# Two expert tiles' up products moved into the dense layer's tail

**Profiler page.** One profiled execution on the slowest core, in us unless ns is written; L12 is line 12 of the kernel. 1 busy time (PEld: TensorE's weight loads), 2 busy tenths in 40 slices (PEclk: granted clock), 3 DMA queues, 4 the chain that ended last, 5 costly groups with the idle time before them and its releaser, 6 DMA issues. The chain is left out here.

```text
span 1663.2 us, 36700 instructions
## 1 busy us (share of the span) xinstructions
PE 1626.7 (98%) x12835; PEld 1368.6 (82%) x12836; DVE 998.3 (60%) x1902; ACT 718.8 (43%) x1648; POOL 456.0 (27%) x580
## 2 busy tenths in 40 slices
PE   7999999999999999999999999998999999999996
PEld 6988989778888888888888888887788888888885
DVE  4666666577777777877777777765533223323331
ACT  6878888644444444444444444332211111111111
POOL 2323233342423333232423233301211212212121
PEclk9999999999999999999999999999999999999999
DMA  5555555354545353553535353323521151107500
GB/s 174 189 203 174 196 193 177 135 203 169 188 136 194 135 187 134 155 174 133 189 133 196 133 191 140 105 105 114 197 84 38 46 221 58 45 33 276 209 31 18
DMA packets 82834, 241.63 MB, mean 145 GB/s; under 512 B 16065, under 2 KB 16450, under 8 KB 77392
## 3 DMA queue, kind: packets, MB, share of 16 engines
q1 hardware_dynamic: 72400, 212.29, 36.6%
q0 software_dynamic: 10368, 28.53, 5.2%
HBM read 144.28 MB, written 98.65 MB: 146 GB/s over the span
## 5 line engine op out<-in xcount | busy, mean ns | idle before, releaser
L941 PE MATMUL ps_y<-weights,g_hi 128*128 128x512 f32 x1152 | 355.6, 390 | 4.1 <-DVE g_lo L1227 4.1
L824 POOL TENSOR_TENSOR e_split<-e_split 128x512 fp32r<-128x512 f32 x128 | 165.0, 1289 | 452.6 <-ACT e_split L1057 452.6
L941 PEld LDWEIGHTS ps_y<-weights,g_hi 128*128 128x128 f32 x1152 | 215.6, 188 | 51.6 <-DVE g_lo L1227 7.3
L1051 ACT ACTIVATE angle<-angle,half_pi 128x512 f32<-128x512 f32 x144 | 104.4, 725 | 305.4 <-DVE angle L1247 305.4
L941 PE MATMUL ps_y<-weights,g_lo 128*128 128x512 f32 x576 | 224.3, 389 | 0.0
L925 PE MATMUL ps_h<-x_hi,weights 128*128 128x512 f32 x640 | 213.4, 394 | 0.0
L1538 PE MATMUL ps_out<-weights,t_hi 128*128 (+1 forms) x624 | 196.6, 396 | 2.0 <-DVE t_lo L1723 2.0
L925 PE MATMUL ps_h<-x_odd,weights 128*128 128x512 f32 x768 | 187.5, 393 | 0.0
L1522 PE MATMUL ps_hid<-weights,r_hi 128*128 (+1 forms) x624 | 172.4, 398 | 2.0 <-DVE r_lo L1694 1.5
L925 PEld LDWEIGHTS ps_h<-x_odd,weights 128*128 128x128 f32 x768 | 142.4, 188 | 29.0
L1235 DVE TENSOR_SCALAR turns<-turns 128x512 f32<-128x512 f32 x144 | 75.2, 523 | 142.1 <-ACT turns L1035 133.9
(11 more groups left out here) (218 smaller groups left out, 2970.4 us busy)
## 6 DMA issues: line engine op xcount, KB each, us to landing
expert_weights_split<-e_split SPq DMA_DIRECT2D x128, 512.0 KB, 2.7
weights<-expert_weights_split SPq DMA_DIRECT2D x40, 1024.0 KB, 6.4
e_split<-in_moe_w SPq DMA_DIRECT2D x128, 256.0 KB, 2.7
vv<-in_v_pad SPq DMA_DIRECT2D x32, 640.0 KB, 4.4
place<-in_qk_t SPq DMA_DIRECT2D x16, 576.0 KB, 5.8
qk<-in_qk_t SPq DMA_DIRECT2D x16, 576.0 KB, 6.1
x_transposed<-room POOLq DMA_DIRECT2D x32, 288.0 KB, 5.1
x_rows<-place SPq DMA_DIRECT2D x9, 1024.0 KB, 5.8
```

The costliest lines, as they stand in the source:

```text
L824: nc.gpsimd.tensor_tensor(e_split[f % 2][:, 1, :], e_split[f % 2][:, 1, :].bitcast(F32), e_split[f % 2][:, 0, :].bitcast(F32), ALU.subtrac ...
L941: ins = nc.tensor.matmul(ps_y[j][:, :], x, wout_s[:, f, s, :], start=(f == 0 and n == 0), stop=(f == FT - 1 and n == 2))
L1051: nc.scalar.activation(angle[f % 2][:, :], angle[f % 2][:, :], ACT.Sin, bias=half_pi[:, 0:1], scale=-1.0).then_inc(cos_done, 1)
```

**Timings so far.**

| what | value |
|---|---|
| time, median of 3 runs (lowest, highest) | 1664.37 us (1663.49, 1665.06) |
| the profiled execution: its time, its span | 1664.86 us, 1663.2 us |
| TensorE matmul busy, over the span | 1626.7 us, 98% |
| VectorE, ScalarE, GpSimd busy | 998.3, 718.8, 456.0 us |
| TensorE busy in 1152 to 1156, 1156 to 1160, 1160 to 1164, 1164 to 1168 us | 2.75, 3.40, 2.00, 2.50 of 4 us each |
| granted TensorE clock in the same stretches | 1.00, 0.66, 0.50, 0.50 |
| the same from 1168 to 1172, from 1172 to 1176 | 0.63, 1.00 |

**Task.**

```python
x = attention(q, k, v, w_phi)            # 4608 rows of 512
h = x @ w_in                             # 512 x 2048
x = (h * np.cos(h)) @ w_out              # 2048 x 512
logits = x @ w_gate + modality_bias[modality_id]
e_idx = np.argmax(logits, axis=1)        # one of 8 experts
gate_w = softmax(logits)[arange(N), e_idx]
for e in range(8):
    mask = e_idx == e
    h = np.maximum(x[mask] @ w1[e], 0.0) # up, 512 x 1024
    out[mask] = gate_w[mask, None] * (h @ w2[e])   # down, 1024 x 512
```

**Change tried.** The rows of tiles 0 and 1 are transposed and split, and multiplied with the up weights, in the first program block: tile 0's transposes ahead of the last output products, the first half of its up products behind them, the second half behind the transposes of the last x2 block, tile 1's up products behind the logits. The fetch of tile 2's rows goes there too. The buffers for this move: the row parts into the dense layer's x_lo, the up products stay in PSUM banks across the boundary. In the second block the steps of tiles 0 and 1 are written out in a new order (`first`); the lists are turned behind tile 2's up products instead of tile 1's, and tile 3's rows are transposed behind tile 1's down products instead of ahead of them.

```diff
+            ps_r, ps_hid = ps_h[0], ps_h[1:3]
+            tail_banks = [ps_t] + ps_y[1:BT]
...
 (GpSimd, dense block)
+                    pool.wait_ge(rT_done, 1)
+                    pool.wait_ge(likely_done, 1)
+                    nc.gpsimd.indirect_dma_start(rows[0], None, x2_dram,
+                                                 bass.IndirectOffsetOnAxis(ap=fetch[:, 2:3], axis=0),
...
 (TensorE, dense block)
                             outputs(i, FT - 2)
+                            transpose_rows(0)
                             outputs(i, FT - 1, last=True)
...
+                    pe.wait_ge(g_done, FT * NBLK)
+                    up_products(0, range(0, KD // 2))
                     pe.wait_ge(placed, NBLK)
-                    pe.wait_ge(g_done, FT * NBLK)
-                    for j in range(BT):
-                        pe.wait_ge((x2_act, x2_dve)[j % 2], 2 * (NBLK - 1) + j // 2 + 1)
-                        for c in range(KD):
...
+                    for done in (x2_act, x2_dve):
+                        pe.wait_ge(done, 2 * NBLK)
+                    for c in range(KD):
+                        for j in range(BT):
+                            ins = nc.tensor.transpose(tail_banks[c][:, j * P:(j + 1) * P], x2[:, j, c * P:(c + 1) * P], ident[:, :])
+                        ins.then_inc(x2T_done, 1)
+                    up_products(0, range(KD // 2, KD))
+                    transpose_rows(1)
...
                     ins.then_inc(logits_turned, 1)
+                    up_products(1, range(KD))
...
 (ScalarE, dense block)
+                    rows_high(0)
...
+                    act.wait_ge(up_done, 1)
+                    act.wait_ge(x2_stored, 16 * (NBLK + 1))
+                    nc.scalar.activation(hid[:, 0:512], ps_hid[0][:, :], ACT.Relu).then_inc(relu_act, 1)
+                    rows_high(1)
...
 (VectorE, dense block)
+                    rows_low(0)
...
+                    dve.wait_ge(up_done, 1)
+                    dve.wait_ge(x2_stored, 16 * (NBLK + 1))
+                    nc.vector.tensor_scalar(hid[:, 512:FE], ps_hid[1][:, :], 0.0, None, ALU.max).then_inc(relu_dve, 1)
+                    rows_low(1)
                     choose(NBLK, tail=True)
                     count(NBLK)
...
 (expert block, all engines)
-                body(0, 0, None)
-                between()
-                body(1, 1, 0)
+                first()
                 body(2, 0, 1)
...
 (GpSimd)
+                    def first():
+                        store_rows(0)
+                        pool.wait_ge(slots_done, 1)
+                        fetch_rows(3, 1)
...
 (TensorE, in body; EARLY is 3)
+                        late = isinstance(t, int) and t == EARLY - 1
+                        if late:
+                            turn_lists()
+                        elif t is not None:
+                            transpose_rows(t + 1, 1 - odd)
+                        if d is not None:
+                            down_products(d, e_down, w_down)
+                        if late:
+                            transpose_rows(t + 1, 1 - odd)
                         if t is not None:
-                            transpose_rows(t + 1, 1 - odd)
...
+                            transpose_hidden(t)
...
+                    def first():
+                        transpose_hidden(0)
+                        transpose_rows(2, 0)
+                        down_products(0, *weights(0))
+                        transpose_hidden(1)
...
 (ScalarE)
+                    def first():
+                        turned_high(0)
+                        hidden_relu(1)
+                        rows_high(2, 0)
+                        turned_high(1)
...
 (VectorE)
-                    last_rows()
-                    rows_low(0)
-                    choose_lists()
-                    weigh(0, 0)
-                    dve.wait_ge(x2_stored, 16 * (NBLK + 1))
-                    tile_loop(dve, body, between=make_plan)
+                    def first():
+                        last_rows()
+                        turned_low(0)
+                        hidden_relu(1)
+                        rows_low(2)
+                        weigh(0, 0)
+                        choose_lists()
+                        weigh(1, 1)
+                        scale_result(0, 0)
+                        weigh(2, 0)
+                        turned_low(1)
+                        make_plan()
```

More of the change, by code:

```diff
@@ L145, in attention_then_two_moe_layers @@
         w_ready = [new_sem(f"w_ready{i}") for i in range(2)]
+        rT_done = new_sem("rT_done")
+        rhi_done = new_sem("rhi_done")
+        rlo_done = new_sem("rlo_done")
+        up_done = new_sem("up_done")
+        relu_act = new_sem("relu_act")
+        relu_dve = new_sem("relu_dve")
+        likely_done = new_sem("likely_done")
         PARTS = 8
@@ L571, in attention_then_two_moe_layers @@
             top4 = sb("top4", [P, BT])
-            apart = sb("apart", [P, 472])
+            likely_rows = sb("likely_rows", [P, 2, NE])
+            apart = sb("apart", [P, 456])
             x_lo = [sb("x_lo0", [P, KD, BLK], F32R), x_odd[:, 1, :, :]]
@@ L580, in attention_then_two_moe_layers @@
             x2 = place[:, :].rearrange("p (j d) -> p j d", j=BT)
+            r_hi, r_lo = (x_lo[0][:, n, :].rearrange("p (c r) -> p c r", r=P) for n in range(2))
+            likely = [likely_rows[:, n, :] for n in range(2)]
+            hid = place[:, DM:DM + FE]
             x2_flat = logitsT
@@ L872, in _ @@
                             first_rows()
+                    pool.wait_ge(rT_done, 1)
+                    pool.wait_ge(likely_done, 1)
+                    nc.gpsimd.indirect_dma_start(rows[0], None, x2_dram,
+                                                 bass.IndirectOffsetOnAxis(ap=fetch[:, 2:3], axis=0),
+                                                 bounds_check=pool.to_reg(ROWS - 1), oob_is_err=False).then_inc(fetched[0], 16)
                 @block.tensor
@@ L974, in body, with transpose_rows, up_products @@
                             outputs(i, FT - 2)
+                            transpose_rows(0)
                             outputs(i, FT - 1, last=True)
+                    def transpose_rows(t):
+                        if t == 0:
+                            pe.wait_ge(g_done, FT * (NBLK - 1) + FT - 3)
+                        pe.wait_ge(fetched[t], 16)
+                        wait(pe, rlo_done, t)
+                        for c in range(KD):
+                            ins = nc.tensor.transpose(ps_r[:, c * P:(c + 1) * P], rows[t][:, c * P:(c + 1) * P], ident[:, :])
+                        ins.then_inc(rT_done, 1)
+                    def up_products(t, chunks):
+                        if chunks[0] == 0:
+                            for ready in w_ready:
+                                pe.wait_ge(ready, 4 * PARTS)
+                            pe.wait_ge(rlo_done, t + 1)
+                            wait(pe, relu_act, t)
+                            wait(pe, relu_dve, t)
+                        for c in chunks:
+                            for n, (x, s) in enumerate(((r_hi, 0), (r_hi, 1), (r_lo, 0))):
+                                for h in range(2):
+                                    ins = nc.tensor.matmul(ps_hid[h][:, :], x[:, c, :], w_all[:, 0, 2 * c + h, s, :],
+                                                           start=(c == 0 and n == 0), stop=(c == KD - 1 and n == 2))
+                        if chunks[-1] == KD - 1:
+                            ins.then_inc(up_done, 1)
                     step(LAST, False, True, True, part="begin")
@@ L982, in _ @@
                     blocks(pe, body)
-                    banks = [ps_t] + ps_h
+                    pe.wait_ge(g_done, FT * NBLK)
+                    up_products(0, range(0, KD // 2))
                     pe.wait_ge(placed, NBLK)
-                    pe.wait_ge(g_done, FT * NBLK)
-                    for j in range(BT):
-                        pe.wait_ge((x2_act, x2_dve)[j % 2], 2 * (NBLK - 1) + j // 2 + 1)
-                        for c in range(KD):
-                            ins = nc.tensor.transpose(banks[c][:, j * P:(j + 1) * P], x2[:, j, c * P:(c + 1) * P], ident[:, :])
-                            if j == BT - 1:
-                                ins.then_inc(x2T_done, 1)
+                    for done in (x2_act, x2_dve):
+                        pe.wait_ge(done, 2 * NBLK)
+                    for c in range(KD):
+                        for j in range(BT):
[3 more added lines that the diff above has]
+                    transpose_rows(1)
                     for done in (tail_act, tail_dve):
@@ L1067, in _, with rows_high @@
                     step(LAST, False, True, True, part="begin", between=split_first)
+                    def rows_high(t):
+                        act.wait_ge(rT_done, t + 1)
+                        wait(act, up_done, t)
```

(141 more changed lines are left out.)

**After the run.** About level: a run takes 0.2% more time than it did.

| | before | changed |
|---|---|---|
| median, 20 runs each (lowest, highest) | 1663.97 us (1661.37, 1668.08) | 1667.62 us (1665.52, 1669.84) |
| span of the profiled execution | 1663.2 us | 1666.4 us |

The changed kernel is slower: the ratio is 1.002, with a 95% interval of 1.0013 to 1.0027. TensorE is busy for 1626.7 us in both profiled executions, so the span's 3.2 us more is time in which it stands idle. Where it runs at the lower clock counts as busy, and both kernels have such a stretch.

A forecast was written before the change was run, and what follows sets the result against it. Behind the boundary VectorE's chain, then tile 3's fetch, was taken to bound: of 9 us gained at down 0, 3.2 remain at up 3, weighed with the lower clock to about 2, giving 1662.3 us, range 1658.3 to 1665.5.

The forecast's parts named there:

- The path: Expert block's start: tail filled, then VectorE's chain to the slots, tile 3's fetch, transposes, up 3 at 1198.
- the sum along it: Up to tile 3's up products: 3.2 of 9 us lead left; weighed with the lower clock, gain about 2 us.
- tile 1's up products: End of the dense layer's tail, behind the logits: 5.5 us; 2.4 longer if the clock fell during the logits.
- transposes and split of tile 3's rows: Between the landing of tile 3's rows at 1196 and up 3 at 1198: 1.8 us.
- The tail gives two up stages for about 7 us: Dense layer's tail: expert block begins about 1169, not 1162, with two up stages done; down 0 9 us earlier.
- VectorE's chain is what bounds: Behind the boundary: cells, relu 1, lists (5.8), plan (4.4), gates, relu 2 and slots in series; slots at about 1189.5.
- The fetch takes 1.0 us to issue and 5.8 to land: Tile 3's rows, fetched after the slots amid the next expert's weights, land at 1196.
- TensorE stands, and the clock may fall again: After down 1, done at 1190.5: lower clock, somewhat likelier than not, makes tile 0's excess of 2.4 us paid again.
- The stand of 5.5 us: TensorE, done with down 1 at 1190.5, stands some 5.5 us before tile 3's rows land at 1196.
- The way to a slower end that was named: Clock falls during the logits (up 1 2.4 us longer) and the fetch lands 2 us later: 1666; slower, chance 0.07.
- What TensorE has at tile 3's up products lasts to the end: From tile 1 on TensorE is dense, so any lead when tile 3's up products begin should last to the end.
- The rival: Theory B, set up after the measurement: the second expert's weights, 7.8 us later, are the loss; no chance given.

**Why the prediction was wrong.**

The measured outcome, 1667.62 us against 1663.97 (ratio 1.002, 1.0013 to 1.0027), has one main cause: TensorE stands 6.9 us for tile 3's rows. This and the lower clock that it brings (1.5 to 1.8 us) outweigh the 7.4 us gained in the dense layer's tail. The numbers of these rows, a part of the list of slots, come at the end of VectorE's work on the lists and the plan (at 1191.0, 7.8 us later than in the kernel before), and the fetch of the rows then runs beside the second expert's weights. With the plan moved behind the list of slots, and nothing else, the kernel took 1658.88 us, 8.7 less than the changed one and faster than the kernel before (0.997, 0.9957 to 0.9982). With other rows fetched in their place, so that nothing waits for the list, it took 1656.85. The forecast was 1662.3, in a range of 1658.3 to 1665.5, a small gain; an end slower by over 0.2% had been given a chance of 0.07. The path was forecast rightly; the failed step is the sum along it. Its terms for tile 1's up products (5.5 us, measured 7.32), for the fetch (5.8, measured 7.3) and for the transposes and split of tile 3's rows (1.8, measured 2.4) were too small, and the clock's price was carried at half.

- **The tail gives two up stages for about 7 us, and tile 0's down products start 9 us earlier.** Right in kind, too large: 7.4. The term that was mis-sized is tile 1's up products at the end of the tail, put at 5.5 us. They took 7.32, because the clock, at 1.00 throughout the up products, transposes and 8-column logit products before them, fell to 0.50 at 1164, less than 1 us after they began, and stayed there until 1167.5. The expert block began at 1171.05, not 1169. Of the five traces that have this tail, four show 7.31 or 7.32 us here and one, at clock 1.00, 5.73. What decides between the two wasn't found, and no run changed the tail.
- **Behind the boundary VectorE's chain is what bounds.** Right: 20.0 us from the block's start to the slots were measured, 20.5 forecast (1169 to 1189.5). Its lateness (1191.0 against 1189.5) is the block's own late start.
- **The fetch takes 1.0 us to issue and 5.8 to land.** This is the second mis-sized term: 7.3 us to land. The 5.8 was the median of three fetches in the kernel before, of 3.5 us without weights beside it and of 8.8 and 5.8 with them. The 8.8 is this very fetch, issued there too 0.8 us behind the first of the weights; it cost nothing, as the rows landed at 1193.2 and TensorE, busy with tile 0's down and tile 2's up products, came to them at 1194.23. With the weights held back the same fetch took 3.4 us and the kernel 1662.06. The Trainium skill, in "DMA: Bandwidth & Descriptors", section "Issuing engines are not separate DMA queues", says that DMAs started by SyncE and by GpSimd run on the same 16 DMA engines and interleave; the two durations, 3.4 and 7.3 us, agree with it.
- **TensorE stands, and the clock may fall again, for 2.4 us, somewhat likelier than not.** It did: 1.00 until 1194, 0.50 from 1195 to 1204.9, with TensorE idle since 1192.65. With 28 useless matmuls in the stand the clock stayed at 1.00 and the kernel took 1665.83, 1.8 less, so the price was 1.5 to 1.8 and not 2.4. The Trainium skill, in "TensorE: Matmul & The Clock Gate", section "What's actually happening", has the clock set by how busy the engine has recently been; this run agrees, since busy work that computes nothing was enough.
- **The sum.** The lead before the stand was 1.6 us less than forecast. The stand of 5.5 us became 6.9. Transposes and split, put at 1.8, take 2.4 even at full clock (1191.89 to 1194.32 with the plan moved). The clock, put at 2.4 and weighed to about 1.2, cost 1.5 to 1.8. Together that is some 4 of the 4.6 us between a forecast gain of 2 us and tile 4's up products that start 2.6 us late. The way to a slower end that was named, clock down around the logits and a fetch that lands 2 us later, 1666 us, is nearly what happened.
- **What TensorE has at tile 3's up products lasts to the end.** Right but for 0.6 us of the 3.2 between the two traces: a tile of the loop takes 12.29 us instead of 12.28, in the changed kernel and with the plan moved alike. With the plan moved, the lead over the changed kernel was 9.25 us at tile 4 and 9.24 at the last down products.

The rival, that the second expert's weights start 7.8 us later (1191.34 against 1183.56), has no share. The chain of waits named them ahead of tile 4, but tile 4 belongs to the first expert: the second expert's weights are first used some 135 us after the last of them is in. And with the loads held back a further 6 us the kernel got faster, by 5.6 us. What the weights do cost is time of the fetch that runs beside them.

**What to carry to other kernels.**

Work moved forward on the busiest engine brings only what the next serial chain on another engine lets through: add up that chain from the point where it starts, and put what the next transfer needs ahead of what only later stages need. Here the order of two pieces on VectorE, 4.4 us of plan in front of 0.3 us of slots, was the difference between 0.2% slower and 0.3% faster. A fetch that lies on the path should leave before a bulk load, not just behind it, and its landing time is read from a fetch with the same transfers beside it, not from a median over mixed ones. What the chain of waits names as the releaser is tested by moving that thing, and by asking whether the waiting work uses it at all: a gap of the same length with another name beside it, as the 0.4 us at the loop's entry, is no wait for either.

**What the runs showed of the hardware.**

- One indirect fetch of 128 rows of 2,080 bytes took 3.3 to 3.5 us from issue to landing with no weights loading beside it (six fetches in four traces) and 4.9 to 8.8 beside 1 MB weight loads (16 fetches in six traces, all issued from 1170 to 1215 us). In the changed kernel tile 3's took 7.3, with 410 to 426 GB/s moved in each whole us from 1194 to 1197.
- The granted clock fell under dense matmuls: from 1.00 to 0.51 at 1164.0 in the changed kernel, with TensorE busy 4.00 of 4 us in each window from 1148 on. What TensorE did before it was 8-column logit products from 1159.9 to 1163.4, and then 0.6 us of tile 1's up products. It was back at 1.00 from 1167.5, and these up products had cost 1.6 us more (7.32 against 5.73 in the one of five traces of this sequence that shows no fall).
- Ahead of tile 4's up products, the first in TensorE's loop, TensorE stands idle for 0.36 to 0.44 us in all six traces. The weights' name stands beside this gap in four of them.
